# Score levels of a chunked linear-attention kernel issued in pairs

**Profile.** One profiled execution on the slowest core, in us unless ns is written; L12 is line 12 of the kernel. 1 busy time (PEld: TensorE's weight loads), 2 busy tenths in 40 slices (PEclk: granted clock), 3 DMA queues, 4 the chain that ended last, 5 costly groups with the idle time before them and its releaser, 6 DMA issues.

```text
span 1698.5 us, 48585 instructions
## 1 busy us (share of the span) xinstructions
PE 1612.4 (95%) x19986; PEld 1525.1 (90%) x19986; DVE 1129.0 (66%) x2376; ACT 771.0 (45%) x1550; POOL 175.8 (10%) x236
## 2 busy tenths in 40 slices
PE   1888899999999999999999999999999999999999
PEld 1566898899999999999999999899998999999998
DVE  7888778768577577677677686676785775732221
ACT  3676454534444544534535444444444445332222
POOL 2111332301001011011010010010010010000000
PEclk9889999999999999999999999999999999999999
DMA  4797999977757876777757767677677677578866
GB/s 142 257 318 277 389 338 349 324 251 220 245 172 228 264 209 201 236 213 237 240 173 246 226 212 241 188 221 257 199 221 231 203 219 231 162 223 262 252 218 207
DMA packets 176218, 403.52 MB, mean 238 GB/s; under 512 B 31616, under 2 KB 65408, under 8 KB 176000
## 3 DMA queue, kind: packets, MB, share of 16 engines
q1 hardware_dynamic: 176000, 400.42, 73.2%
HBM read 357.88 MB, written 42.47 MB: 236 GB/s over the span
## 4 chain that ended last, share of the span: by engine, by line
PE 83%; DVE 3%; DMA 2%; issue 2%; ACT 0%; POOL 0%; SPq 0%; DVEq 0%; ACTq 0%
PE hps L1001 34%; PE ops L1015 34%; PE sc L897 8%; PE yps L924 3%; DMA wb<-split 1%; DVE n_mw L644 1%; PE sc L973 1%; PE sc L910 1%; PE yps L950 1%; DMA wa<-split 1%; PE ops L1046 1%; PE yps L959 0%; DVE U L648 0%; DVE U L647 0%; DVE hid L861 0%
## 5 line engine op out<-in xcount | busy, mean ns | idle before, releaser
L1015 PE MATMUL ops<-wb,hid 128*128 128x384 f32 x3456 | 670.4, 340 | 5.4 <-DVE acc L812 2.1
L1015 PEld LDWEIGHTS ops<-wb,hid 128*128 128x128 f32 x3456 | 594.7, 188 | 14.6 <-issue 4.9
L1001 PE MATMUL hps<-xt,wa 128*128 128x384 f32 x2304 | 445.4, 337 | 5.4 <-DMA wa<-split 3.3
L1001 PEld LDWEIGHTS hps<-xt,wa 128*128 128x128 f32 x2304 | 402.5, 188 | 7.6 <-DMA wa<-split 3.7
L861 DVE TENSOR_TENSOR hid<-act_t,hid 128x384 fp32r<-128x384 f32 x384 | 223.7, 583 | 249.4 <-ACT act_t L565 172.0
L565 ACT ACTIVATE hid<-hps 128x384 fp32r<-128x384 f32 x256 | 125.8, 491 | 472.2 <-PE hps L1001 472.2
L897 PEld LDWEIGHTS sc<-qx,K 64*64 64x64 f32 x9984 | 172.0, 142 | 83.0 <-issue 82.8
L1001 PE MATMUL hps<-x2t,wa 128*128 128x384 f32 x1152 | 218.5, 336 | 12.4 <-issue 12.4
L897 PE MATMUL sc<-qx,K 64*64 64x32 f32 (+1 forms) x9984 | 190.6, 227 | 38.3 <-ACT qx L474 20.5
L1001 PEld LDWEIGHTS hps<-x2t,wa 128*128 128x128 f32 x1152 | 200.3, 188 | 14.9 <-issue 14.5
L701 DVE TENSOR_TENSOR Q<-Q,T 128x512 f32<-128x512 f32 x168 | 115.8, 689 | 124.4 <-ACT qx L474 120.4
(11 more groups left out here) (108 smaller groups left out, 1300.5 us busy)
## 6 DMA issues: line engine op xcount, KB each, us to landing
wa<-split SPq DMA_DIRECT2D x384, 384.0 KB, 4.1
wb<-split SPq DMA_DIRECT2D x384, 384.0 KB, 3.8
split<-w_split SPq DMA_DIRECT2D x36, 768.0 KB, 6.4
ins<-heads_in SPq DMA_DIRECT2D x48, 512.0 KB, 6.6
split<-hid SPq DMA_DIRECT2D x12, 768.0 KB, 5.4
w_raw<-w SPq DMA_DIRECT2D x40, 192.0 KB, 5.6
act_t<-w SPq DMA_DIRECT2D x24, 192.0 KB, 5.2
vd<-values SPq DMA_DIRECT2D x24, 192.0 KB, 3.8
```

The source lines that it names most:

```text
L1001: mm = pe.matmul(hps[:, j % 2, 0:TB], w[:, a, k], x[:, c, k], start=(k + a + c == 0), stop=(k == KT_ - 1 and a == 1))
L1015: mm = pe.matmul(ops[:, t, 0:DM], hid[:, j % RH, a, t * C:(t + 1) * C], wb[:, j % RB, c], start=first and a + c == 0, stop=last and a == 1)
```

**Starting point.**

| | before |
|---|---|
| time, median of 3 runs | 1699.67 us (1699.62 to 1700.54) |
| profiled execution | 1700.25 us, span 1698.5 us |
| PE busy | 1612.4 us, 95% |
| PEld busy | 1525.1 us, 90% |
| DVE busy | 1129.0 us, 66% |
| ACT busy | 771.0 us, 45% |
| POOL busy | 175.8 us, 10% |
| score matmuls (line 897) | 9984, busy 190.6 us |
| mean granted clock of TensorE | 0.988 |

**Computes.**

```python
# q, k, v, a_re, a_im: (4, 8, 768, 48)
scale = np.minimum(mag, 0.999) / (mag + 1e-06)      # mag = |a|
for t in range(S):
    new_re = ar * S_re - ai * S_im
    new_im = ar * S_im + ai * S_re
    S_re, S_im = new_re + k[t] (x) v[t], new_im
    y[:, :, t] = q[t] @ S_re
x = y as (3072, 384)
for e in range(4):                                  # 384 -> 1024 -> 384
    out += p[:, e] * (relu(x @ w1[e]) @ w2[e])
h = out @ w_in                                      # 384 -> 2048 -> 384
return maximum(0.01 * h, h) @ w_out
```

**Change tried.** Levels one and two are issued by TensorE one right behind the other in slot 0, three and four in slot 4, five and six in slot 8. To let a second level be written while the first is unmerged, `side(s)` puts even levels into the other quarter of each 128-column group of `sc`. A merge waits for the second level of its pair, and an even level waits for one merge fewer. The steps of ScalarE and VectorE are given other slots to suit.

```diff
--- before.py
+++ after.py
@@ -35,14 +35,14 @@
 SPITCH = 2 * D
 
 
-PE_AT = {0: ["s1"], 3: ["s2"], 4: ["s3"], 6: ["s4"], 7: ["s5"], 9: ["s6"], 10: ["s7"],
+PE_AT = {0: ["s1", "s2"], 4: ["s3", "s4"], 8: ["s5", "s6"], 10: ["s7"],
          11: ["t"], 12: ["z"], 14: ["x"]}
-ACT_AT = {0: ["k1"], 1: ["n1"], 2: ["x3"], 3: ["n2"], 4: ["k2", "x4"], 5: ["k3", "x5", "n3"], 6: ["x6"], 7: ["k4", "n4"],
-          8: ["x7", "k5"], 10: ["k6", "o"], 11: ["t"], 12: ["c"], 13: ["+x1"], 14: ["y", "s", "+k0"], 15: ["+x2"]}
-DVE_AT = {0: ["q1"], 1: ["k1", "m1"], 2: ["+n1"], 3: ["q2", "m2"],
-          4: ["k2", "q3", "+n2"], 5: ["m3", "k3", "q4"], 6: ["m4", "+n3"],
-          7: ["k4", "q5", "m5"], 8: ["k5", "q6", "+n4", "+u0", "+u1"], 9: ["m6", "+u2", "+u3", "+u4", "+u5"],
-          10: ["k6", "+d6", "+d5", "+d4", "+d3", "+d2"], 11: ["+d1", "+d0"],
+ACT_AT = {0: ["x3", "k1"], 1: ["x4", "k2", "n1"], 2: ["n2"], 3: ["n3"], 4: ["x5", "k3"], 5: ["x6", "k4"], 6: ["n4"],
+          8: ["x7", "k5"], 9: ["k6"], 10: ["o"], 11: ["t"], 12: ["c"], 13: ["+x1"], 14: ["y", "s", "+k0"], 15: ["+x2"]}
+DVE_AT = {0: ["q1"], 1: ["k1", "q2", "k2", "m1"], 2: ["m2", "+n1"], 3: ["q3", "+n2"], 4: ["+n3"],
+          5: ["k3", "q4", "k4", "m3"], 6: ["m4", "+u0"], 7: ["q5", "+n4", "+u1", "+u2"],
+          8: ["+u3", "+u4", "+u5", "+d6"], 9: ["k5", "q6", "k6", "m5", "m6"],
+          10: ["+d5", "+d4", "+d3", "+d2"], 11: ["+d1", "+d0"],
           12: ["+w"], 13: ["+m0", "s"], 14: ["+q0", "+k0", "y"]}
 POOL_AT = {5: ["+d"], 9: ["+t"]}
 SCANS = 3 * 14
@@ -221,6 +221,10 @@
 
             return (b * (CB // 2) + c // 2 + 1) * 16
 
+        def side(s):
+
+            return C // 4 * ((s + 1) % 2)
+
         def half(ap, m, which):
 
             return ap.rearrange("p s (j two m) -> p s j two m", two=2, m=m)[:, :, :, which, :]
@@ -720,7 +724,7 @@
                         dve.wait_ge(consts, CONSTS)
                     dve.wait_ge(y_done, floor(n))
                     dve.wait_ge(y_cpd, floor(n))
-                dve.wait_ge(sc_done, n * 8 + s + 1)
+                dve.wait_ge(sc_done, n * 8 + s + 1 + (s % 2 if s else 0))
                 dve.wait_ge(masked, floor(n * 7 + s))
                 dve.sem_inc(passed, 1)
                 if s == 0:
@@ -732,7 +736,7 @@
                     A[:].rearrange("p h (j two m) -> p h j two m", two=2, m=m)[:, :, :, 1, :],
                     masks[:, s - 1, 0:C // 4].rearrange("p (j m) -> p j m", m=m).unsqueeze(1)
                     .broadcast_to([P, H, 32 // m, m]).bitcast(I32),
-                    sc[:].rearrange("p g (a w) -> p (g a) w", w=C)[:, :, 0:C // 4]
+                    sc[:].rearrange("p g (a w) -> p (g a) w", w=C)[:, :, side(s):side(s) + C // 4]
                     .rearrange("p h (j m) -> p h j m", m=m)).then_inc(masked, 1)
 
             def state(n, b, c):
@@ -878,7 +882,7 @@
                 if s == 1:
                     pe.wait_ge(s_rdy, floor(n * 2))
                 pe.wait_ge(qx_rdy, n * 7 + s)
-                pe.wait_ge(masked, n * 7 + s)
+                pe.wait_ge(masked, n * 7 + s - (s % 2 == 0))
                 pe.wait_ge(k_rdy, n * 8 + s)
                 pe.wait_ge(k_cpd, n * 7 + s - 1)
                 for a in range(0, NP, 1 if s < LV else 2):
@@ -887,7 +891,7 @@
                             for hf in range(2):
                                 r, o = TOKENS[hf], TOKENS[sh]
                                 if s < LV:
-                                    to = sc[o, hf, a * C:a * C + C // 4]
+                                    to = sc[o, hf, a * C + side(s):a * C + side(s) + C // 4]
                                     w = K[r, s % 2, pl, a * C + 64 * sh:a * C + 64 * sh + 64]
                                     x = qx[r, s % 2, pl, a, C // 4 * sh:C // 4 * sh + C // 4]
                                 else:
```

**Effect.** New time over old: 1.0062, so slower.

| | before | after |
|---|---|---|
| time, median of 5 runs | 1699.67 us (1696.59 to 1700.66) | 1710.67 us (1706.89 to 1711.73) |
| ratio to before, 95% interval | | 1.0062 (1.0051 to 1.0073) |
| profiled execution / its span | 1700.25 / 1698.5 us | 1707.35 / 1705.6 us |
| score matmuls, busy | 190.6 us | 176.5 us |
| first dense matmul starts at | 157.97 us | 161.88 us |

The change makes the kernel 0.62% slower, 11 us, where 17.7 us less had been forecast.

A forecast was written before the change was run, and what follows sets the result against it. The prediction took TensorE to bound the kernel beside the dense layers; 63 joins at 0.21 to 0.35 us save 13 to 22 us, likeliest 17, the first three chunks about 1 us or nothing, giving 1682 us, range 1673 to 1692.

The forecast's parts named there:

- TensorE bounds the kernel where the change acts: Between 400 and 1400 us TensorE is busy 987.3 of 1000 us at full clock, VectorE 706, ScalarE 452.
- A join saves 0.21 to 0.35 us: Beside the dense layers, three joins in each of 21 chunks, 63 in all, save 13 to 22 us, likeliest 17.
- The change removes changes between kinds of matmuls and no arithmetic: On TensorE, only changes between dense and score matmuls go; entering and leaving a burst costs 0.21 us beyond it.
- Levels three to six have whole slots of slack: What the joins newly demand for these levels seems to be there in time, with whole slots to spare.
- Level seven is the tightest: Its key steps, query step and VectorE merges need near 3 us in about 7 us behind levels five and six.
- the slow case: VectorE's series late for level seven, TensorE waiting about 1.5 us per chunk: 1719 us; slower by over 0.2%, chance 0.06.
- The first three chunks give 1 us or nothing: In the first attention stage, before the dense layers, VectorE and DMA hold the chunks: about 1 us more gain or nothing.

**Why the prediction was wrong.**

The prediction: 1682 us, range 1673 to 1692, faster with chance 0.89. Measured: 1710.67 us, 0.62% slower.

**The main cause.** TensorE's own instructions arrive late inside the joined bursts. Its program is brought by DMA in 161 blocks of 16384 bytes, 256 instructions each (the trace records 41268, 161.2 times 256). A joined burst is 128 matmuls and 128 weight loads, as many instructions as one block holds, used up in 2.0 us; nine dense matmuls are 18 instructions in 1.56 us. Where the next block falls due late in such a burst (behind 82 or more of its matmuls) while the DMA engines are full with weights, TensorE can stop in the middle of it: nine times beside the dense layers, 0.6 to 3.0 us each, 15.9 us in all, where the kernel before never stopped in one there. Behind four of the stops the granted clock fell to 1.2 GHz for 3.4 us; with one spell behind a wait of level seven there are five after 200 us, against none before, which cost 8.5 us more (an estimate: 1.7 us for each spell).

The places of the stops show the cause: in the traces of all eight kernels that were run, each of the 55 stops of more than 0.35 us inside a group of like matmuls, after 160 us and with no wait that the profile shows, ends at the same place in TensorE's instructions counted by 256, with 193 or 194 ahead.

Four runs bear it out. With 128 idle instructions put ahead of the whole program, and nothing else changed, the time fell from 1710.7 to 1696.4 us; the stops stood half a block elsewhere in the work, at the same place of the count. With 256 the long stops stood after the same number of matmuls as without. With half the weight bytes after the first block it fell to 1686.7 us, as the stops after 400 us fell from 14.2 to 1.0 us; these and three spells of low clock fewer are 18.3 of the 20.4 us between the profiled executions. With seven of the 72 joins undone, among them the four with the longest stops, it was 1696.6 us. In the profiled executions of the kernels with 128 idle instructions and with the seven joins undone some 4.5 us of the gain lie ahead of the first dense matmul, where a change of that size is also seen between kernels that are alike there.

The Trainium skill, on the page Advanced Engine Details and Errata, section ISA Cache, states that an engine holds its instructions in lines of 16KB, 256 instructions, and has 32KB for them, TensorE 128KB. The packets' 16384 bytes, the stops' common place in a count by 256 and the places that 256 more instructions left untouched agree with the size of a line; how much TensorE holds no run here shows.

Point by point:

- *TensorE bounds the kernel where the change acts.* Right: it was busy 987 of 1000 us in the middle before. But it was taken from this that everything that doesn't wait on another engine's data is free to be issued. The supply of instructions is a resource as well, and no row of the page names it except as "issue" and one line for the queue.
- *A join saves 0.21 to 0.35 us; 63 of them 13 to 22 us.* Right in mechanism and size. A pair takes 2.00 us joined and 2 x 1.06 apart, and an entry and exit of 0.21 us goes: 0.33 us. A chunk free of other trouble fell from 64.38 to 63.25 us. 63 x 0.33 is 20.8 us, near the upper bound.
- *The change removes changes between kinds of matmuls and no arithmetic, so the sum has only that term.* This step failed. Halving the number of these bursts doubled their length, and all nine stops came late in a burst, after 82 to 127 of its 128 matmuls, more than a burst had before. The losses, 15.9 us of stops and 8.5 us of lower clock, 24.4 us together, are larger than the gain of 20.8.
- *Levels three to six have whole slots of slack.* Wrong in the third chunk of each block. There the slots are only an `mlp_in` long, 1.6 us instead of 3.1, as no `mlp_out` is due yet. ScalarE's two steps of level four now stand ahead of the next evictions, and TensorE waited for these seven times, 8.0 us. The slack was read from one stretch and carried to slots that are half as long. With the two steps one slot later 7.4 us of these waits went, yet the time was 1709.1 us, and its interval overlaps that of the changed kernel; stops and a wait of 4.7 us for merges stood in their place. It is a second cost, not the main one.
- *Level seven is the tightest; the slow case has it late by 1.5 us in each chunk, 1719 us.* The time came near that case, its mechanism did not occur: level seven waited 1.0 and 1.7 us in two of the 21 chunks beside the dense layers, less than before the change (1.6 us in three).
- *The first three chunks give 1 us or nothing.* In the profiled execution they cost 3.9 us, with waits of 2.6 to 3.4 us for the merge of level two and 2.7 us for that of level six, and one stop of 2.87 us. It is not steady: in four other kernels with the same first stage and no idle matmuls in front, the first dense matmul started at 157.5 to 160.1 us, against 157.97 before and 161.88 in this execution.

The profiled execution is 3.3 us quicker than the median of the changed kernel; what differs between its executions was not traced.

**What to carry to other kernels.**

Before you gather small matmuls into longer bursts, count their instructions against the block in which the program is fetched: here 256 instructions in 2 us, beside DMA engines full with weights, cost more than the joins gave. A stop in the middle of a run of like instructions, charged to "issue" and at a place with no wait in the program, is the sign; look at the instruction queue and at DMA's busy share in the microseconds before it, and number the engine's instructions: stops of this kind shared one place of 256. Where such stops are suspected, shift the program by half a block of idle instructions: if the time moves, compare two orderings of work at more than one shift before you judge them. And read slack from the shortest slot that a list of steps will be used in, not from the usual one.

**What the runs showed of the hardware.**

- 128 idle instructions at the head of TensorE's program made the changed kernel 14 us faster (ratio 0.9981 instead of 1.0062), although nothing that follows was changed; 256 left the long stops where they were.
- In eight traces all 55 stops of this kind ended with 193 or 194 of TensorE's recorded instructions ahead, beyond a multiple of 256, in score bursts and in dense groups alike.
- The fetch ahead of each of the nine stops took 0.9 to 1.1 us and began 2.2 to 2.6 us before the stop ended, whether that lasted 0.6 or 3.0 us. With the weight bytes halved the stop at the same matmul was 0.63 us instead of 2.52. That a fetch waits behind packets of other queues on the same engines would explain it; the traces show only that the engines were nearly full ahead of it, and no run separates this from a slower request.
- In the changed kernel, beside the dense layers, stops of 2.52, 2.86 and 3.02 us, and one of 1.77 us, were followed within about 1.5 us by 3.4 us at 1.2 GHz; one of 2.82 us was not, nor one of 1.75 us in a dense group, nor those of 0.6 to 0.9 us.
- An idle fp32 matmul of two columns ran as two matmuls of 0.215 us each, 128 of them in 27.5 us.
